# Queries and keys with features on rows, loaded straight into the operands of the scores, two key buffers, and the scale moved into the masking

### Which function is being tuned?

```python
B, H, S, D = 2, 8, 768, 64; block, window = 32, 16
k_sum = k.reshape(B, H, nb, block, D).max(axis=3)
v_sum = v.reshape(B, H, nb, block, D).mean(axis=3)
scores_l = scale * q @ k^T                       # kept where |i - j| < window
scores_s = scale * q @ k_sum^T + log(block)
a = softmax(concat(where(mask, scores_l, -1e9), scores_s))
x = a @ concat(v, v_sum)
...
x = moe(x)        # top-1 of 8 experts, token by token, a gate carries the choice over
out = mix(x)      # FFT along tokens and features, layer norm, 512 -> 2048 -> 512, residuals
```

### Which lines change?

The program is given queries and keys already as (pair, 2 x 64 features, 768 tokens). They are loaded into the operands themselves, the keys into one of two buffers. Transposes and the ScalarE copies of stage() go. The queries are no longer scaled: the mask is stored divided by the scale, with its sign turned, and the masking instruction multiplies by minus the scale after the addition. The order of the loads in the sync engine's queue changes with it.

```diff
--- before.py
+++ after.py
...
         mask[:, v, NB:][(np.abs(i - j) < WINDOW) & (j >= 0) & (j < S)] = 0.0
-    put("mask", -mask)
+    put("mask", mask / SCALE)
...
         a = Cut(arena)
-        q_raw, k_raw = (a(ST * P).rearrange("p (t h d) -> p t h d", t=ST, h=2) for _ in range(2))
-
         qT = a(4 * S).rearrange("p (b u h q) -> p b u h q", b=2, u=UNITS, h=2)
-        kT = a(KTW)
-
         k_win = a(2 * UNITS * KW).rearrange("p (b u n) -> p b u n", b=2, u=UNITS)
...
         pT = a(2 * 2 * P).rearrange("p (b a h q) -> p b a h q", b=2, a=2, h=2)
+        kT = a(2 * KTW).rearrange("p (b s) -> p b s", b=2)
         pT_end = a.at
...
-            def load_qk(i):
-                for raw, dram, signal in ((k_raw, k_dram, k_in), (q_raw, q_dram, q_in)):
-                    for hh in range(2):
-                        sp.dma_start(raw[:, :, hh, :], dram[bass.ds(2 * i + hh, 1)].rearrange("a p t d -> p (a t) d")).then_inc(signal, 16)
+            def load_k(i, par):
+                sp.dma_start(kT[:, par, PRE:PRE + S], k[i]).then_inc(k_in[par], 16)
+
+            def load_q(i, par):
+                for hh in range(2):
+                    r = slice(D * hh, D * hh + D)
+                    sp.dma_start(qT[r, par, :, hh, :], q[i, r].rearrange("d (u q) -> d u q", q=HQ)).then_inc(q_in[par], 16)
...
-            load_qk(0)
+            load_k(0, 0)
+            load_q(0, 0)
             sp.dma_start(cst[:, P:late], consts[:, P:late]).then_inc(consts_in, 16)
...
             load_v(0, 0)
+            load_k(1, 1)
             load_blocks(1, 1)
+            load_q(1, 1)
             def next_pair(i, par, more=True, constants=False):
-                sp.wait_ge(qk_ps, 3 * (i + 1))
-                load_qk(i + 1)
+                sp.wait_ge(av_ps, ST * i + SIX)
+                load_v(i + 1, 1 - par)
                 if more:
...
                     load_blocks(i + 2, par)
+                    sp.wait_ge(kwin_ok, i + 1)
+                    sp.wait_ge(kmax_ok, i + 1)
+                    load_k(i + 2, par)
                 if constants:
                     sp.dma_start(cst[:, late:], consts[:, late:]).then_inc(tables_in, 16)
-                sp.wait_ge(av_ps, ST * i + SIX)
-                load_v(i + 1, 1 - par)
+                if more:
+                    sp.wait_ge(s_ps, ST * (i + 1))
+                    load_q(i + 2, par)
...
             pool.memset(zero_row, 0.0).then_inc(v_cleared, 1)
-            def windows(i, par):
+            def windows(i, par, first=False):
                 half = UNITS // 2
-                early = kT[:, 0:S].rearrange("p (u n) -> p u n", u=UNITS)
-                late = kT[:, HQ:].rearrange("p (u n) -> p u n", u=UNITS)[:, :, 0:WK - HQ]
-                pool.wait_ge(qk_sb, 3 * i + 1)
+                early = kT[:, par, 0:S].rearrange("p (u n) -> p u n", u=UNITS)
+                late = kT[:, par, HQ:].rearrange("p (u n) -> p u n", u=UNITS)[:, :, 0:WK - HQ]
+                pool.wait_ge(k_in[par], 16 * ((i + 2) // 2))
+                if not first:
+                    pool.wait_ge(masked_ok, ST * (i - 1) + THREE)
                 pool.sem_inc(waited, 1)
                 pool.tensor_copy(k_win[:, par, 0:half, NB:NB + HQ], early[:, 0:half])
-                pool.wait_ge(qk_sb, 3 * i + 2)
-                pool.sem_inc(waited, 1)
                 pool.tensor_copy(k_win[:, par, half:UNITS, NB:NB + HQ], early[:, half:UNITS])
...
-            def keys(i, par):
-                windows(i, par)
+            def keys(i, par, first=False):
+                windows(i, par, first)
                 block_max_columns(i, par)
             pool.sem_inc(ksum_ok, 1)
-            keys(0, 0)
+            pool.wait_ge(cleared, 1)
+            keys(0, 0, True)
             block_sums(1, 1, True)
...
-            act.activation(neg_max[:, 0:1], kT[:, 0:1], ACT.Exp).then_inc(warm, 1)
-
-            def stage(i, par, piece):
...
+            act.activation(neg_max[:, 0:1], kT[:, 0, 0:1], ACT.Exp).then_inc(warm, 1)
...
-                    if 1 <= t < 4 and not last_pair:
-                        stage(i + 1, 1 - par, t - 1)
                     if t >= ST - 2 and not last_pair:
...
-            for piece in range(3):
-                stage(0, 0, piece)
             with act.Fori(0, HP // 2) as step:
...
             dve.memset(probs[:, :, :, KW:KG], GUARD)
-            for tile in (qT, xa[:, :, DM + 2:XW], kT[:, 0:PRE], oh, capped[:, 0:1]):
+            for tile in (qT[0:D, :, :, 1], qT[D:P, :, :, 0], xa[:, :, DM + 2:XW], kT[:, :, 0:PRE], oh, capped[:, 0:1]):
                 dve.memset(tile, 0.0)
             dve.memset(table_i[:, :], 0)
-            link(dve.memset(kT[:, PRE + S:KTW], 0.0))
+            link(dve.memset(kT[:, :, PRE + S:KTW], 0.0))
             dve.sem_inc(cleared, 1)
...
-                dve.wait_ge(qk_sb, 3 * i + 2)
+                dve.wait_ge(k_in[par], 16 * ((i + 2) // 2))
                 dve.wait_ge(ksum_ok, i + 1)
-                dve.tensor_reduce(k_max, kT[:, PRE:PRE + S].rearrange("p (n j) -> p n j", j=BLOCK), axis=AX.X, op=ALU.max).then_inc(kmax_ok, 1)
+                dve.tensor_reduce(k_max, kT[:, par, PRE:PRE + S].rearrange("p (n j) -> p n j", j=BLOCK), axis=AX.X, op=ALU.max).then_inc(kmax_ok, 1)
...
                     last = dve.tensor_tensor_reduce(out=masked[:, t % 3, a, :], in0=S_BANK[t % 2][:, KW * a:KW * a + KW], in1=mask[:, var_, :],
-                                                    scale=1.0, scalar=3.0e38, op0=ALU.add, op1=ALU.min, accum_out=neg_max[:, slot + a:slot + a + 1])
+                                                    scale=-SCALE, scalar=3.0e38, op0=ALU.add, op1=ALU.min, accum_out=neg_max[:, slot + a:slot + a + 1])
                 last.then_inc(masked_ok, 1)
...
-            def stage(i, par, piece):
...
             def scores(i, par, t):
                 if t == 0:
-                    pe.wait_ge(qk_sb, 3 * i + 3)
+                    pe.wait_ge(q_in[par], 32 * ((i + 2) // 2))
                     pe.wait_ge(kwin_ok, i + 1)
...
                         scores(i + 1, 1 - par, t + 2 - ST)
-                    if t < 3 and not last_pair:
-                        stage(i + 1, 1 - par, t)
                     if isinstance(i, int):
...
-            for piece in range(3):
-                stage(0, 0, piece)
+            pe.wait_ge(cleared, 1)
             scores(0, 0, 0)
...
     arrays = {f"in_{n}": np.ascontiguousarray(inputs[n]) for n in names}
+    for n in ("in_q", "in_k"):
+        arrays[n] = np.ascontiguousarray(arrays[n].reshape(PAIRS, 2, S, D).transpose(0, 1, 3, 2)).reshape(PAIRS, 2 * D, S)
     arrays["consts"], arrays["four"] = with_gates(cols, consts, inputs["moe_w_gate"], inputs["moe_w_local"]), four
```

More of the change, by code:

```diff
@@ L346, in pair_of @@
             return [sem(f"{name}{i}") for i in range(n)]
-        ident_in, consts_in, tables_in, cleared, v_cleared, k_in, q_in = sems("ident_in consts_in tables_in cleared v_cleared k_in q_in")
-        v_in = pair_of("v_in")
-        qk_ps, qk_sb, kmax_ok, ksum_ok, kwin_ok, halved, vsum_ok, vmean_ok = sems("qk_ps qk_sb kmax_ok ksum_ok kwin_ok halved vsum_ok vmean_ok")
+        ident_in, consts_in, tables_in, cleared, v_cleared = sems("ident_in consts_in tables_in cleared v_cleared")
+        k_in, q_in, v_in = pair_of("k_in"), pair_of("q_in"), pair_of("v_in")
+        kmax_ok, ksum_ok, kwin_ok, halved, vsum_ok, vmean_ok = sems("kmax_ok ksum_ok kwin_ok halved vsum_ok vmean_ok")
         blocks_set, = sems("blocks_set")
@@ L423, in build @@
         block = ctx.enter_context(nc.Block())
-        q_dram = q.rearrange("b h (t p) d -> (b h) p t d", p=P)
-        k_dram = k.rearrange("b h (t p) d -> (b h) p t d", p=P)
         v_dram = v.rearrange("b h s d -> (b h) s d")
@@ L523, in _ @@
                     load_w1(e, 2 + n, w1_first[2 + n])
-            sp.wait_ge(qk_ps, 3 * PAIRS)
             sp.wait_ge(s_ps, ST * PAIRS)
```

### What does the profiler show before the change?

One profiled execution on the slowest core, in us unless ns is written; L12 is line 12 of the kernel. 1 busy time (PEld: TensorE's weight loads), 2 busy tenths in 40 slices (PEclk: granted clock), 3 DMA queues, 4 the chain that ended last, 5 costly groups with the idle time before them and its releaser, 6 DMA issues.

```text
span 594.2 us, 10243 instructions
## 1 busy us (share of the span) xinstructions
PE 566.6 (95%) x3096; PEld 466.6 (79%) x3097; DVE 333.0 (56%) x931; ACT 241.8 (41%) x456; POOL 122.5 (21%) x135
## 2 busy tenths in 40 slices
PE   3799998999999999999999999999999999999997
PEld 2677977878878888888668888888888888888886
DVE  3878689668872684532677745554533434533333
ACT  3578766545322472321227333334333333332331
POOL 5666645303710001000100422004100000200000
PEclk9999999869999999999999999999999999999999
DMA  8979843893556553821125500000100000100001
GB/s 155 186 157 197 165 94 111 298 376 117 206 185 242 178 177 104 302 99 35 58 85 213 213 1 0 1 0 1 71 2 0 2 1 0 72 0 1 0 1 71
DMA packets 62103, 61.98 MB, mean 104 GB/s; under 512 B 45488, under 2 KB 45744, under 8 KB 61040
## 3 DMA queue, kind: packets, MB, share of 16 engines
q1 hardware_dynamic: 57328, 47.79, 28.7%
q0 software_dynamic: 3440, 11.32, 5.0%
q10 hardware_dynamic: 1296, 2.38, 1.3%
HBM read 48.58 MB, written 12.89 MB: 103 GB/s over the span
## 4 chain that ended last, share of the span: by engine, by line
PE 87%; DVE 6%; issue 2%; ACT 2%; DMA 2%; DVEq 0%; SPq 0%; ACTq 0%; POOL 0%; POOLq 0%
PE bank L2197 22%; PE bank L2184 22%; PE bank L1988 12%; PE bank L2015 11%; PE bank L1849 3%; PE bank L1822 2%; PE bank L1892 2%; PE bank L1874 2%; PE bank L1858 2%; PE bank L2000 1%; PE bank L1884 1%; PE bank L1976 1%; PE bank L2135 1%; DVE parts L1499 1%; PE bank L2091 1%
## 5 line engine op out<-in xcount | busy, mean ns | idle before, releaser
L2184 PE MATMUL bank<-parts 128*128 128x512 f32 x576 | 139.7, 392 | 0.4 <-DVE parts L1499 0.4
L2197 PE MATMUL bank<-parts 128*128 128x512 f32 x576 | 138.2, 389 | 0.0
L2197 PEld LDWEIGHTS bank<-parts 128*128 128x128 f32 x576 | 108.2, 188 | 22.4
L2184 PEld LDWEIGHTS bank<-parts 128*128 128x128 f32 x576 | 107.4, 188 | 22.7 <-issue 0.6
L1499 DVE TENSOR_TENSOR parts<-arena,parts 128x512 fp32r<-128x512 f32 (+1 forms) x108 | 78.2, 755 | 76.8 <-ACT parts L953 75.1
L1988 PE MATMUL bank<-parts 128*128 128x512 f32 x312 | 77.8, 406 | 1.1 <-DVE parts L1499 1.1
L2015 PE MATMUL bank<-parts 128*128 128x512 f32 x312 | 77.0, 398 | 0.8 <-DVE parts L1499 0.8
L1988 PEld LDWEIGHTS bank<-parts 128*128 128x128 f32 x312 | 59.6, 195 | 13.7 <-issue 1.6
L2015 PEld LDWEIGHTS bank<-parts 128*128 128x128 f32 x312 | 57.0, 188 | 12.3 <-DVE parts L1499 1.3
L953 ACT ACTIVATE parts<-arena 128x512 fp32r<-128x512 f32 x48 | 30.2, 630 | 82.9 <-PE bank L2197 82.9
L1792 DVE SCALAR_TENSOR_TENSOR parts<-bank,parts 128x512 fp32r<-128x512 f32 x48 | 33.2, 691 | 46.8 <-ACT parts L990 46.7
(11 more groups left out here) (247 smaller groups left out, 664.7 us busy)
## 6 DMA issues: line engine op xcount, KB each, us to landing
mid<-in_moe_w SPq DMA_DIRECT2D x16, 512.0 KB, 5.9
arena<-in_moe_w SPq DMA_DIRECT2D x16, 512.0 KB, 6.3
arena<-in_moe_w_ch SPq DMA_DIRECT2D x2, 2048.0 KB, 7.8
arena<-in_moe_w_ch SPq DMA_DIRECT2D x4, 1024.0 KB, 9.1
arena<-in_k SPq DMA_DIRECT2D x16, 192.0 KB, 3.3
arena<-in_q SPq DMA_DIRECT2D x16, 192.0 KB, 4.1
mid<-in_v SPq DMA_DIRECT2D x16, 192.0 KB
x_all<-folded_y SPq DMA_DIRECT2D x6, 512.0 KB, 6.4
```

What stands on the lines that cost most here:

```text
L2184: last = pe.matmul(bank[2 + f % 2][:, 0:GN], w[:, f % 2, r], x[:, par, c, :], start=(c == 0 and w is m1_hi and x is cT_hi), stop=(c == DC ...
L2197: last = pe.matmul(bank[4 + t][:, :], x[:, f % 2, r], w[:, f % 2, :], start=(f == 0 and x is g_hi and w is m2_hi), stop=(f == MC - 1 and w ...
```

### How long did it take before?

| | |
|---|---|
| time, median of 3 (lowest to highest) | 595.13 us (592.87 to 597.75) |
| the profiled execution's own time | 596.45 us |
| its span | 594.2 us |
| granted TensorE clock, mean of the span | 0.989 |
| PE busy | 566.6 us, 95% |
| DVE busy | 333.0 us, 56% |
| ACT busy | 241.8 us, 41% |
| POOL busy | 122.5 us, 21% |
| DMA | 62103 packets, 61.98 MB; 45488 packets under 512 B |

### What happened to the run time?

The edit hardly moved the run time (+0.45%).

The changed kernel takes 599.04 us (median of 20 runs; 595.09 to 607.83) against 595.58 us before. The 607.83 us belong to one slow run, which the ratio leaves out. The ratio is 1.0045, 95% interval 1.0027 to 1.0063: slower by 2.7 us by the ratio and by 3.5 us by the medians, where 11 us less had been forecast. The profiled execution spans 598.7 us; PE is busy 560.8 us of it (566.6 before), ACT 219.9 (241.8), DVE 333.0, and the mean granted clock is 0.974 (0.989). The work did go; idle time and half clock (TensorE at 1.2 instead of 2.4 GHz) came.

The account below looks back on a forecast made before the run. TensorE was taken as the tightest engine in the attention, later VectorE at about 8.3 us a pair. Gains of 2.6 + 1.5 + 4.5 + 3.3 = 11.9 us, taken as 10.5, gave 584.6 us, range 580.0 to 590.0.

Parts of the forecast that it names:

- the transfers become fewer, and each is asked for a pair ahead, so I expect no new wait for them: Key and query loads: a key row is 3 KB instead of 256 B pieces, so no new wait was expected.
- The strongest case named for slower: 256 B query loads queue behind value and block loads, holding each pair's first scores 2 to 3 us; ends near 603 us.
- the sum: All gains over the attention added, 2.6 + 1.5 + 4.5 + 3.3 = 11.9 us, of which 10.5 us were taken.
- The gain at the start: First scores wait for GpSimd's clearing, copies and block maxima, coming at about 9.4 instead of 11.97 us: 2.6 us gained.
- the first pair gains 1.5 us more: Start of the attention: the first pair gains 1.5 us beyond the 2.6 us from earlier first scores.
- The gain per pair: Attention: pairs 1 to 3 gain about 1.5 us each (4.5), pairs 4 to 6 1.3, 1.0 and 1.0 us (3.3).
- a floor of about 8.3 us a pair on VectorE: Attention after pairs 1 to 3: VectorE, by estimate at about 8.3 us a pair, then limits.
- The work taken away: Each pair loses 12 transposes and 5 activations, giving back 1.3 us of TensorE and 3 us of ScalarE time.

### Why was the prediction wrong?

The forecast was 584.6 us, faster by 11 us, a ratio of 0.982. Measured were 599.04 us against 595.58, ratio 1.0045 (1.0027 to 1.0063). Of the 2.2% between the two, the runs put 1.0 on the order of the block loads, 0.8 on the first load for pair 1 (four runs, with part of it a higher clock), and 0.4 are left.

**The main cause is the order of the loads in SyncE's queue, which the diff changed along with the layout.** The loads of the value blocks now stand behind the wait for the value products and behind eight value loads. GpSimd, which works in order, waits for these blocks (24.4 us in all, 14.3 us of it after the first; for no block load before) and lays out the next pair's keys only after summing them, and TensorE waits for those keys: 17.4 us, of which 9.4 us are the start, against 1.7 us before. With nothing but the block loads put back in front, the changed kernel took 593.71 us, ratio 0.9942 (0.9908 to 0.9976), 6 us less, and all waits for block loads but the first were gone. With that order put into the kernel before, transposes kept, it took 599.39 us, ratio 1.0039 (1.0006 to 1.0071); so the order costs time without the new layout too. There TensorE did not wait longer for GpSimd (1.7 us in both), but for the raw queries and keys, 10.8 us against 7.8, whose loads stood behind the block loads as well as the value loads. The chain from blocks over GpSimd to TensorE rests on the changed kernel alone.

**The step that failed first** was "the transfers become fewer, and each is asked for a pair ahead, so I expect no new wait for them". It looked at sizes and at the key and query loads. For these it held: TensorE waited for neither in the attention of the changed kernel. It did not walk the in-order queue for the blocks, where the wait in front of them can be read in the diff. The Trainium skill's page "PSUM — Partial Sum Buffer" (section "Engine vs sequencer instructions") says that GpSimd's queue is strict first in, first out; the trace agrees, with key copies of 0.5 us each held behind a wait of 4.27 us and six microseconds of sums. The strongest case named for slower had the query loads queueing behind value and block loads. The place was right, the victim in the changed kernel was another: the block loads behind the value loads.

**The idle time was paid a second time through the clock**, a term that the sum did not have. In the changed kernel TensorE ran at half clock, 1.2 GHz, for about 6 us after each of two waits, of 3.94 us (until 27.20 us) and 3.29 us (until 50.75 us): four instructions of the scores took 1.2 us, and 0.6 us at full clock; the granted clock was 0.69 from 24 to 35 us and 0.72 from 45.5 to 55.5 us. With 24 transposes that feed nothing put in front of these two waits, TensorE came out of both at full clock (four instructions in 0.70, then 0.60 us) and the kernel took 594.59 us, ratio 0.9986 (0.9961 to 1.0010), some 3.5 us less. This overlaps with the first cause, since the waits bring the clock down, and the two must not be added. The Trainium skill's page "TensorE: Matmul & The Clock Gate" (section "HAM oscillation — how this bites in real kernels") describes work that starts at half rate again after each wait for data; the trace agrees, in these two stretches.

**The gain at the start was real and was lost at once.** "The scores at about 9.4 us: 2.6 us gained" came out at 9.36 us. But "the first pair gains 1.5 us more" left out that pair 1's keys are laid out behind pair 1's block sums, whose blocks landed at 19.24 us. So pair 1's scores began at 27.20 us, against 27.51 before: of 4.1 us, 0.3 us were left. With the block loads in front for every pair and those of pair 1 also asked for ahead of pair 0's values, the kernel took 587.54 us (four runs), ratio 0.9864 (0.9801 to 0.9927), and its first scores of pair 1 came at 25.49 us.

**The gain per pair was taken too high.** Forecast was about 1.5 us for each of pairs 1 to 3, with a floor of about 8.3 us a pair on VectorE. In the kernel of 587.54 us, whose waits for blocks are gone, a pair took 9.17 us against 10.01 before: 0.84 us. The work taken away was judged well: PE's busy time fell by 1.58 us (forecast 1.3) and ACT's by 2.80 (forecast 3; it is six activations a pair, not five, 456 against 408 in all). But VectorE, busy 7.82 of the 9.17 us, and the chain between the engines now seem to set the pace. From pair 1's to pair 4's key copies this kernel gained 30.62 - 28.67 = 1.95 us, where 4.5 were forecast; from pair 4's to pair 7's 40.40 - 38.91 = 1.49 us, where 3.3 were forecast. At pair 7's key copy the whole gain was 97.96 - 92.24 = 5.72 us, where the sum had 11.9. That its time still comes within 3 us of the forecast owes something to the clock: the mean over its runs was 0.994, against 0.988 for the kernel before. That VectorE alone is the limit was not tested.

So the direction of the layout was right: with the old order of the block loads it is worth 0.6%, some 3.5 us, and with pair 1's blocks early too 1.4%, some 8 us by the ratio. Early blocks were not tried in the kernel before, but its GpSimd waited for no block load: it began pair 1's sums at 18.52 us, when VectorE had finished pair 0's. What was timed was layout and order together.

### What carries over to other kernels?

When a diff moves a load in an in-order queue, list for each load the wait in front of it and the moment its consumer first needs it; a load that needs only an old event must not stand behind a wait for a recent one. Then ask the same of the in-order consumer: what else does it hold back while it waits? Work taken from the tightest engine also takes away its reserve against idle time, so price every new wait of a few microseconds (1.9 to 3.9 us here) twice, once as idle time and once as the half clock behind it.

### What did the runs show of the hardware?

- Two VectorE instructions on 24 x 768 elements took 1.11 us with GpSimd idle in the changed kernel. They took 3.16 us in the kernel with pair 1's blocks early, and 3.17 us in the kernel before, when a GpSimd addition of 128 x 1024 elements began beside them; they ended 0.4 us after that addition. The Trainium skill's page "SBUF — State Buffer" (section "SBUF: two separate sides") says that a VectorE operation in a two-port mode, or one with two inputs in SBUF, and a GpSimd operation take a shared pair of ports under an exclusive lock, for a whole instruction; the times fit, but no run shows which mode VectorE was in.
- TensorE's clock fell to half in a stretch where the profile shows no idle time. In the kernel before, PE was busy 20.00 of 20.00 us here, at a mean granted clock of 0.66 (windows):

```profile
110.00:130.00 20.00, 20.00 (x110) 17.80 (x110) 11.92 (x30) 9.20 (x12) 0.01 (x1) 0.66 1.01 387
```

  What ran when it fell were the gate's products, with 9 columns each, and transposes. It does not happen in every run: the kernel before took 593.45 us at a mean clock of 0.999 and 600.59 us at 0.977. Some 3 us of difference between two kernels can be this alone, so single profiles can't be compared to that precision. What starts it was not tested.
- The granted clock is shown as 1.00 from the first instruction on, while four score instructions take 1.05 us until about 22 us and 0.60 us later in the kernel before; with only the block loads put back in front in the changed kernel, they take 1.04 us as late as 28.92 us under a column of 1.00. At the start the durations tell the level, not the column.
